# Down matmuls of the 256-column groups one slot later, with four halves of the gate buffers, and attention units in other slots

**Profiler page.** How to read it: one execution, slowest core, us unless ns; L and a number is a source line. 1 busy time by engine, 2 the same in 40 slices (tenths; PEclk the granted TensorE clock), 3 DMA queues, 4 the chain that set the end, 5 groups by cost and what they waited for, 6 DMA issues and landing times.

```text
span 903.7 us, 19330 instructions
## 1 busy us (share of the span) xinstructions
PE 880.4 (97%) x7890; PEld 731.4 (81%) x7890; DVE 516.4 (57%) x917; ACT 454.0 (50%) x859; POOL 69.5 (8%) x63
## 2 busy tenths in 40 slices
PE   7798899999999999999999999999999999999997
PEld 4787898888888888888888888888888888888885
DVE  6878975566555556633355655555454555454543
ACT  5876676666566666654677532332332232323222
POOL 3112211111111111100000100000000000000000
PEclk9999999999999999999999999999999999999999
DMA  8711223113111311500222200200200200200001
GB/s 280 221 59 48 86 78 114 44 34 89 45 45 63 101 45 33 183 3 1 71 88 88 70 1 1 70 1 0 70 1 1 70 1 0 71 1 1 35 1 38
DMA packets 22318, 50.86 MB, mean 56 GB/s; under 512 B 2384, under 2 KB 3152, under 8 KB 22224
## 3 DMA queue, kind: packets, MB, share of 16 engines
q1 hardware_dynamic: 22224, 49.55, 17.3%
HBM read 40.11 MB, written 9.44 MB: 55 GB/s over the span
## 4 chain that ended last, share of the span: by engine, by line
PE 90%; DVE 3%; DMA 2%; issue 2%; ACT 1%; POOL 1%; SPq 0%; DVEq 0%; ACTq 0%
PE h_ps L531 15%; PE h_ps L532 14%; PE h_ps L533 14%; PE y_ps L531 14%; PE y_ps L532 14%; PE y_ps L533 14%; PE att_ps L656 2%; PE att_ps L667 1%; DMA w_raw<-w 1%; DMA qkf_sb<-qkf 1%; PE att_ps L641 1%; PE att_ps L626 1%; PE att_ps L573 1%; DVE inv L995 0%; DVE g_lo L952 0%
## 5 line engine op out<-in xcount | busy, mean ns | idle before, releaser
L952 DVE TENSOR_TENSOR g_lo<-gate,g_hi 128x512 fp32r<-128x512 f32 (+1 forms) x208 | 136.4, 656 | 340.2 <-ACT g_hi L786 339.5
L531 PE MATMUL h_ps<-x_hi,w_hi 128*128 128x512 f32 (+1 forms) x624 | 238.1, 382 | 4.0 <-issue 1.5
L531 PE MATMUL y_ps<-g_hi,w_hi 128*128 128x512 f32 (+1 forms) x624 | 233.9, 375 | 7.0 <-DVE g_lo L952 6.1
L532 PE MATMUL h_ps<-x_lo,w_hi 128*128 128x512 f32 (+1 forms) x624 | 233.0, 373 | 0.0
L533 PE MATMUL h_ps<-x_hi,w_lo 128*128 128x512 f32 (+1 forms) x624 | 232.7, 373 | 0.0
L532 PE MATMUL y_ps<-g_lo,w_hi 128*128 128x512 f32 (+1 forms) x624 | 232.6, 373 | 0.0
L533 PE MATMUL y_ps<-g_hi,w_lo 128*128 128x512 f32 (+1 forms) x624 | 232.6, 373 | 0.0
L774 ACT ACTIVATE soft<-h_ps 128x512 f32<-128x512 f32 x96 | 57.4, 598 | 266.2 <-PE h_ps L533 265.0
L531 PEld LDWEIGHTS y_ps<-g_hi,w_hi 128*128 128x128 f32 x624 | 117.4, 188 | 30.5 <-DVE g_lo L952 9.7
L531 PEld LDWEIGHTS h_ps<-x_hi,w_hi 128*128 128x128 f32 x624 | 117.3, 188 | 28.0 <-issue 3.4
L533 PEld LDWEIGHTS h_ps<-x_hi,w_lo 128*128 128x128 f32 x624 | 117.4, 188 | 21.2
(11 more groups left out here) (91 smaller groups left out, 563.0 us busy)
## 6 DMA issues: line engine op xcount, KB each, us to landing
w_raw<-w SPq DMA_DIRECT2D x32, 384.0 KB, 6.6
qkf_sb<-qkf SPq DMA_DIRECT2D x24, 448.0 KB, 4.2
v_sb<-v SPq DMA_DIRECT2D x24, 256.0 KB, 4.8
qkf_sb<-qkf SPq DMA_DIRECT2D x24, 224.0 KB, 4.0
qkf_sb<-x_mid SPq DMA_DIRECT2D x6, 768.0 KB, 5.3
out<-y_sb SPq DMA_DIRECT2D x18, 256.0 KB, 2.2
x_mid<-y_sb SPq DMA_DIRECT2D x15, 256.0 KB, 2.3
x_mid<-y_sb SPq DMA_DIRECT2D x6, 128.0 KB, 1.8
```

What stands on the lines that cost most here:

```text
L531: nc.tensor.matmul(out_ap, hi1, hi2, start=start, stop=False, skip_group_check=True)
L532: nc.tensor.matmul(out_ap, hi1, lo2, start=False, stop=False, skip_group_check=True)
L952: nc.vector.tensor_tensor(g_lo[:, t % 2, 0:g.n], gate[:, t % 2, 0:g.n], g_hi[:, t % 2, 0:g.n].bitcast(F32), ALU.subtract).then_inc(glo_don ...
```

**Old kernel.**

| | before |
|---|---|
| median of 3 runs | 905.78 us |
| the profiled execution | 905.68 us, span 903.7 us |
| TensorE matmul (PE) busy | 880.4 us, 97% of the span |
| TensorE weight load (PEld) busy | 731.4 us, 81% |
| VectorE (DVE) busy | 516.4 us, 57% |
| ScalarE (ACT) busy | 454.0 us, 50% |
| GpSimd (POOL) busy | 69.5 us, 8% |
| granted TensorE clock, mean | 0.999 |

**Task.**

```python
f = 1.0 / (1.0 + np.exp(-f_logit))
for t in range(S):
    state = f[:, :, t, :, None] * state + np.einsum('bhd,bhe->bhde', k[:, :, t], v[:, :, t])
    y[:, :, t] = np.einsum('bhd,bhde->bhe', q[:, :, t], state)
# x = y as tokens x (heads * channels)
h = x @ w_in;  g = np.maximum(h, 0.0) + np.log1p(np.exp(-np.abs(h)));  x = g @ w_out      # layer 1
h = x @ w_in2; g = np.where(h >= 1, h, np.where(h <= -1, 0.0, (h + 1) ** 2 / 4.0)); out = g @ w_out2  # layer 2
```

**Patch.**

- For the groups of 256 columns (`deep`) the 512-column buffers `g_hi` and `g_lo` are used as four of 256 columns, `down` comes one slot later (slot s does `down(s - 3)`), the last `down` of group 0 and its `copy_y` move into slot 2 of group 1, and at the end of group 1 two `down`s stand in one slot.
- The splits wait for the `down` of four slices ago.
- Attention units 3 and 4 to 7 start one slot earlier (some keep their slot), the stages of whole units follow one another without a gap on ScalarE and VectorE, and the last step of preparation comes a slot before the unit and the step before it directly ahead.
- ScalarE does the attention work of group 0 after the gate's work of the slot, not before.
- TensorE's wait for the first states moves from before group 0 to the second tile of its first `down`.

```diff
@@ -19,11 +19,13 @@
 SIZES = ((2, 2, 4, 4, 4, 4, 4), (4, 4, 4, 4, 4, 4), (4, 4, 4, 4, 4, 4), (4, 4, 4, 4, 4, 4))
 NMAX = 4 * P
 PREP = (-5, -4, -3, -1)
-WHOLE = (0, 1, 3, 4)
+PREP_FAST = (-5, -4, -3, -2)
+WHOLE = (0, 1, 2, 3)
 WHOLE_PE = (0, 2, 3, 4)
 HALVES = (0, 1, 1, 2, 3)
 HALVES_FAST = (0, 1, 1, 2, 3)
-FAST_STEPS = (1, 4, 7, 10, 12)
+FAST_STEPS = (0, 3, 6, 9, 12)
+DEEP = 2
 HALF = 32
 REST = D - HALF
 HEAD = 2 * HALF
@@ -63,6 +65,15 @@
         return self.unit * P
 
     @property
+    def deep(self):
+
+        return self.G < DEEP
+
+    def columns(self, t):
+        first = NMAX // 2 * (t // 2 % 2) if self.deep else 0
+        return slice(first, first + self.n)
+
+    @property
     def soft(self):
         return self.layer % 2 == 0
 
@@ -90,7 +101,7 @@
 
 def make_steps():
 
-    out = {2: 7, 3: 12}
+    out = {2: 7, 3: 11}
     for u in range(B, UNITS + 1):
         out[u] = FT + FAST_STEPS[u - B] if u <= 2 * B else 2 * FT + 4 * (u - 2 * B - 1)
     return out
@@ -114,7 +125,11 @@
     if g.layer:
         return []
     at = FT * g.index + slot
-    return [(u, PREP.index(at - m)) for u, m in STEP.items() if u < UNITS and at - m in PREP]
+    out = []
+    for u, m in STEP.items():
+        if u < UNITS:
+            out += [(u, s) for s, d in enumerate(PREP_FAST if u <= 2 * B else PREP) if at == m + d]
+    return out
 
 
 def batch(u):
@@ -552,9 +567,11 @@
                 for k in range(KT):
                     if t == 0:
                         pe.wait_ge(y_ps_free[k], g.G + 1)
+                        if g.G == 0 and k == 1:
+                            pe.wait_ge(state_done, FIRST)
                     cw = slice(DM + k * P, DM + (k + 1) * P)
                     mm = three(y_ps[k][:, 0:g.n], w_hi[:, t, cw], w_lo[:, t, cw],
-                               g_hi[:, t % 2, 0:g.n], g_lo[:, t % 2, 0:g.n], t == 0, t == FT - 1)
+                               g_hi[:, t % 2, g.columns(t)], g_lo[:, t % 2, g.columns(t)], t == 0, t == FT - 1)
                     if t == FT - 1 and k < KT - 1:
                         mm.then_inc(y_tile_done[k], 1)
                 mm.then_inc(y_done, 1)
@@ -697,7 +714,14 @@
                         up(g, slot)
                     elif nxt:
                         up(nxt, slot - FT)
-                    down(g, slot - 2)
+                    if not g.deep:
+                        down(g, slot - 2)
+                    elif slot > 2:
+                        down(g, slot - 3)
+                    elif g.G:
+                        down(GROUPS[g.G - 1], FT - 1)
+                    if g.deep and not nxt.deep and slot == FT + 1:
+                        down(g, FT - 1)
                     for u, s in main_at(g, slot, WHOLE_PE):
                         main(u, s)
                     if g.layer == 0 and g.last and slot == 3:
@@ -752,7 +776,6 @@
             up(LAYER0[0], 1)
             increment_whole(0)
             increment_whole(1)
-            pe.wait_ge(state_done, FIRST)
             for g in FIRST_RUN:
                 body(g)
             once_more(pe, general, again, body)
@@ -781,9 +804,9 @@
             def split_hi(g, t):
                 n = FT * g.G + t
                 act.wait_ge(g_done, n + 1)
-                if n >= 2:
-                    act.wait_ge(y_done, n - 1)
-                nc.scalar.activation(g_hi[:, t % 2, 0:g.n], gate[:, t % 2, 0:g.n], ACT.Copy).then_inc(ghi_done, 1)
+                if n >= 4:
+                    act.wait_ge(y_done, n - 3 if g.deep else n - 1)
+                nc.scalar.activation(g_hi[:, t % 2, g.columns(t)], gate[:, t % 2, 0:g.n], ACT.Copy).then_inc(ghi_done, 1)
 
             def copy_y(g):
                 act.wait_ge(y_sb_free, 16 * KT * (g.G + 1))
@@ -858,8 +881,9 @@
                     of, t = (g, slot) if slot < FT else (nxt, slot - FT)
                     for m in first_splits(slot) if g.G == 0 else ():
                         split_w(m)
-                    for u, s in main_at(g, slot):
-                        main(u, s)
+                    if g.G:
+                        for u, s in main_at(g, slot):
+                            main(u, s)
                     if g.layer % 2 == 0 and g.last and slot >= 3:
                         split_w(FT * (g.layer + 1) + slot - 3)
                     if of:
@@ -870,13 +894,19 @@
                         split_hi(g, FT - 1)
                     if of and of.soft:
                         log(of, t)
+                    if not g.G:
+                        for u, s in main_at(g, slot):
+                            main(u, s)
                     for u, s in prep_at(g, slot):
                         prep(u, s)
                     if nxt and nxt.layer > 0 and slot in (6, 8, 10):
                         split_x_in(nxt, (slot - 6) // 2)
+                    if g.deep and g.G and slot == 2:
+                        copy_y(GROUPS[g.G - 1])
                     if not nxt and slot == FT:
                         break
-                copy_y(g)
+                if not (g.deep and nxt.deep):
+                    copy_y(g)
                 if g.layer % 2 == 0 and g.last:
                     split_w(FT * (g.layer + 2) - 1)
 
@@ -947,10 +977,10 @@
             def split_lo(g, t):
                 n = FT * g.G + t
                 dve.wait_ge(ghi_done, n + 1)
-                if n >= 2:
-                    dve.wait_ge(y_done, n - 1)
-                nc.vector.tensor_tensor(g_lo[:, t % 2, 0:g.n], gate[:, t % 2, 0:g.n],
-                                        g_hi[:, t % 2, 0:g.n].bitcast(F32), ALU.subtract).then_inc(glo_done, 1)
+                if n >= 4:
+                    dve.wait_ge(y_done, n - 3 if g.deep else n - 1)
+                nc.vector.tensor_tensor(g_lo[:, t % 2, g.columns(t)], gate[:, t % 2, 0:g.n],
+                                        g_hi[:, t % 2, g.columns(t)].bitcast(F32), ALU.subtract).then_inc(glo_done, 1)
 
             def copy_y(g):
                 dve.wait_ge(y_done, FT * (g.G + 1))
```

**Forecast.** TensorE was taken to hold the chain of waits, not full before 110.5 us; stops of 5.7 + 1.2 + 1.3 = 8.2 us were the most recoverable. A bit over half, 4.5 us, gave 901.3 us, range 897.8 to 905.4.

**After the run.** New time over old: 0.9908, so faster.

The changed kernel takes 898.64 us (median of 5 runs, 898.53 to 900.89), the kernel before 906.82 us in the same measurement (904.86 to 908.05): ratio 0.9908, 95% interval 0.9887 to 0.9928, so some 8 us faster (6.5 to 10). The profiled execution has a span of 896.6 us against 903.7, at the same mean granted clock of 0.999.

The account below looks back on a forecast made before the run.

Parts of the forecast that it names:

- the most that can come back (8.2 us): TensorE's stops in the first two groups: low half 5.7, state 1.2 and queries 1.3 us, of which not all returns.
- The low half: TensorE's wait before a slot's first down matmul, 5.7 us in 8 stops; one slot more should hide nearly all.
- VectorE near its limit: VectorE busy 29.6 of 36 us in group 0, 17.5 of 18.5 us last; TensorE's 2.6 us idle shrinks about 1 us.
- The region was cut too short: First two groups, of 256 columns, taken as about 22 to 110 us, with TensorE full from 110.5 us on.
- Stops that move to the up matmuls: With only two h buffers, up matmuls still wait for the gate of two slots ago; part of the stops only moves.
- The 1.2 us for the state: One TensorE wait for the state in the first two groups, 1.2 us, to fall behind other work.
- the 1.3 us for the queries: One TensorE wait of the scores for the queries, 1.3 us, to be eased by attention units one slot earlier.
- The 1.5 us without a releaser: One TensorE wait in the first two groups, 1.5 us, without a visible releaser; not in the 8.2 us sum.
- Almost whole: TensorE is full from 110.5 us, so what is saved before should reach the end almost whole.
- The feared side: VectorE's whole-unit state product delays gates, about 1.5 us for each of two units and at the groups' seam: 907 us.

**Why the prediction was right in direction and wrong in cause.**

Forecast were 901.3 us, 4.5 us gained; measured were 898.64 us, 8 us gained, inside the range. That it lies inside is in part luck. The stops that the prediction counted as the most that can come back (8.2 us) did go, but so did 2.9 us that it had left out, and 5.0 us of new stops came, so that TensorE's stops between 22 and 112 us fell by 6.1 us. And the slots whose shift matters most stood in it as a side effect. The steps, one by one:

- **The main cause.** The gain is that of the attention units' new slots together with the later down, and the slots carry more of it. Without the later down, the new slots and orders took the kernel to 901.28 us, about two thirds of the gain (ratio to the kernel before 0.9938; all together 0.9908). The part of them that decides is the last preparation step of an attention unit, two slots before the unit and not one: with it alone put back the kernel took 910.06 us (1.0038), the whole gain lost. By itself, in the kernel before, it gave 2.4 us (904.25 us), so it is needed and does not suffice. Units start three slots apart, and with the old distance the steps of two neighbouring units fell into the same slot of VectorE, beside two GpSimd products of 1.3 us each. The prediction did not name that number; here its account of the gain fails. The size of the loss when it is put back is in part open: of the 8.9 us of stops that came with it in the profiled execution, 5.8 us waited for a late result, 3.1 us stood in the middle of units without a visible reason.
- **The low half.** The prediction had nearly all 5.7 us of its stops hidden by the extra slot. Hidden they were, all of them, but the later down with its four buffers alone took 909.62 us, no gain. TensorE then reached the attention units sooner and stood there: 4.3 us for the queries in place of 1.9, 2.7 us for the total in place of 0.7, and 2.2 us at the up matmuls for the gate; another 3.4 us in the middle of units have no visible reason. A stop that is taken away in front of another late result only moves. With the new slots in place the later down is worth about 3 us (901.28 to 898.64 us). With two gate buffers in place of four the whole change took 906.17 us: ScalarE's high half then waited 7.3 us for down matmuls, and with four buffers not at all.
- **VectorE near its limit.** The prediction read VectorE's 17.5 busy of 18.5 us, from 92 to 110.5 us, as nearly the limit, and gave TensorE about 1 us to win there. TensorE's stops in this stretch went from 2.6 us to none. That VectorE paced the stretch fits the trace; its busy time taken as a fixed amount of work was wrong. Beside GpSimd's products a scan of 0.41 us showed 1.52 us and a difference of 0.54 us showed 1.61 us. In the changed kernel VectorE is busy for 14.6 us of the same stretch. The Trainium skill says of this in "SBUF — State Buffer", section "Who interferes with whom", that a VectorE instruction with two inputs in SBUF contends with a GpSimd instruction that reads SBUF, and that the order of issue decides which of them is blocked. The trace agrees: both stretched operations read two SBUF tensors and began 0.03 and 0.09 us behind a product, while in the changed kernel `gate`, with one input in PSUM, kept its 0.42 us inside a product. With the products cut to one column of 128, putting the preparation step back cost 0.37% and not 1.30% (5.4 and 11.4 us by the medians).
- **The region was cut too short.** The prediction took the 256-column groups to end at 110.5 us, where the busy share becomes 100%. The first 512-column matmul starts at 123.89 us (after: at 116.22 us). Busy 100% there is many short attention matmuls, whose modelled ends overlap. It cost the sum nothing, since neither kernel has a stop of TensorE between 112 and 135 us.
- **Stops that move to the up matmuls.** The prediction expected part of them to do so, and it was right: 4.7 us of stops for the gate are new, 4.2 us of them before 39 us, where ScalarE is busy for 15.1 of 16 us with arriving weights and the start wins nothing. Behind 39 us TensorE's stops fell from 8.9 to 1.7 us.
- **The 1.2 us for the state and the 1.3 us for the queries** went, as forecast. The 1.5 us without a releaser was named and left out of the sum; the times point to the inputs of unit 3. VectorE's difference of that unit ran from 68.63 to 69.18 us, and the first up of group 1 started at 69.28 us. The change makes it two slots sooner, and the stop is gone; in the variants with the old slots of unit 3 it stayed, with 1.5 to 2.3 us.
- **What comes back at the end.** "Almost whole" was right: third 512-column up 6.6 us sooner, span 7.1 us shorter.
- **The feared side** (the state product of a whole unit holding the gates, 907 us) shows as VectorE waiting for it in two places, 0.2 and 2.2 us. Behind the longer one TensorE has no stop.

Not settled: with the later down and the new place of the last preparation step, and nothing else of the change, the kernel took 903.40 us. How the 0.58% from there to the whole change divides among the units' steps, the state wait (a stop of 1.2 us), the inputs of unit 3 (a stop of 2.3 us in that kernel) and a stop of 1.8 us in the middle of a unit is open. ScalarE's order in group 0 is worth about 0.2%, within the intervals.

**What to carry to other kernels.**

Where a periodic job runs in several steps beside a main loop, take the slot of each step modulo the period, engine by engine: two steps whose distance is a multiple of the period always meet. Here one step's shift by a slot decided over the whole gain (898.64 or 910.06 us), though alone it was worth 2.4 us. Before believing that an engine's busy time is its work, compare the longest and the shortest run of the same instruction. And before taking one stop away, list what the freed engine would wait for next, and from whom.

**What the runs showed of the hardware.**

- Two inputs in SBUF beside a GpSimd product: the scan of 112x128 took 1.52 us and not 0.41, the difference of 128x384 took 1.61 us and not 0.54; `gate`, with one input in PSUM, kept its 0.42 us. An addition with a single input in SBUF (112x512, `inv<-inv`) was stretched too, in the changed kernel: 1.18 us at 65.74 us, with a product running from 65.33 to 66.63 us, and not 0.42. The profile counts the held time as VectorE busy.
- The clock makes short stops dear: with the preparation step put back, a stop of 2.4 us of TensorE, in which the other engines did nothing either, was followed by some 6 us of work at a granted clock of 0.5. Not every such stop is: behind one of 2.3 us it fell in one variant (the preparation step alone) and did not in another (with the later down as well). The kernel with more stops also scattered more: 906.70 to 914.88 us in ten runs, 898.53 to 900.89 us in five for the whole change.
- In six of the seven variants with the later down, TensorE stood once or twice for 0.4 to 2.4 us in the middle of an attention unit's 64 small matmuls with nothing to wait for in the profile; in the two variants without it, it did not. Beside the longest ones one load of instructions (0.02 MB) ran in the same stretch. The kernels before and after have such loads and no such stop, so the cause is open.
